# Reordering an attention prologue, its handover to the expert products, and the change of layer in a fused kernel

## What was changed

The entries are the same but for two: `load_qk` becomes `load_q` and `load_k`, and `scores` no longer stands for the exponential as well, which gets an entry `exp` of its own. The rest is order. (1) q of tile 1 is loaded ahead of v of tile 0, q a tile further ahead than k, and v, the sinks, the gate and the first weights stand behind the first groups. (2) `prep_q` and `prep_k` of tile T+1 stand before the scores of a group of tile T instead of behind them. (3) The exponentials of heads 0 and 1 stand before the first turn of the group before, those of heads 2 and 3 behind it. (4) In step 0 the left-over pieces have fixed places. (5) In `turning` the sums of pair 1 stand behind P4 and its block instead of before P4; in `turned` the pieces of pair 2 stand later.

```diff
 def attention_order():
-        weights = {4: ("sum_up", 0), 9: ("split_dn", 0, 0), ...
+        others = {1: [("load_v", 2), ("load_up", 0)], 2: [("load_sinks", 0)], 3: [("load_gate",)],
+                  4: [("load_dn", 0), ("sum_up", 0)], 9: [("split_dn", 0, 0)], 10: [("split_dn", 0, 1)],
+                  11: [("load_up", 1)], 12: [("load_dn", 1)], 14: [("sum_up", 1)]}
...
         for c, (T, g) in enumerate(groups):
-            heads4 = [("scores", T, HG * g + j) for j in range(HG)]
-            if g == 0 and T:
-                heads4.insert(2, ("rinv", T - 1))
-            order.append(tuple(heads4))
-            if g == 0 and T + 1 < NT:
-                order.append((("prep_q", T + 1),))
-            elif later:
+            if T + 1 < NT:
+                if g == 0:
+                    order.append((("prep_q", T + 1), ("load_q", T + 3)))
+                elif g == NG - 1:
+                    order.append((("prep_k", T + 1), ("load_k", T + 2)))
+            for j in range(HG):
+                if j == 2 and g == 0 and T:
+                    order.append((("rinv", T - 1),))
+                order.append((("scores", T, HG * g + j),))
+            if c == 0:
+                order.append((("general",),))
+            exps = [("exp", T, HG * g + j) for j in range(HG)]
+            order.append(tuple(exps[0:2]))
+            if later:
                 order.append(later.pop(0))
             if c >= 1:
-                order += turn_pieces(*groups[c - 1])
-            if g == NG - 1 and T + 1 < NT:
-                order.append((("prep_k", T + 1), ("load_qk", T + 2)))
-            elif later:
+                one, two = turn_pieces(*groups[c - 1])
+                order += [one, (exps[2],), two, (exps[3],)]
+            else:
+                order.append(tuple(exps[2:]))
+            if later and T + 1 == NT:
+                order.append(later.pop(0))
+            order += [(load,) for load in others.get(c, [])]
+            if c >= 2:
+                order += value_pieces(*groups[c - 2])
+            if later and T + 1 < NT:
                 order.append(later.pop(0))
             if g == 0 and T:
                 order += row_pieces(T - 1)
-            if c in weights:
-                order.append((weights[c],))
-            if c >= 2:
-                order += value_pieces(*groups[c - 2])
...
+        return order, {"P1": turns + [(("rinv", NT - 1),)], "P5": ahead + [one[0]], "P2": rows + [one[1]] + last,
+                       "P6": [one[2]], "P7": [one[3]], "P3": [two[0]], "P4": [two[1]], "D0": [two[2]], "D1": [two[3]]}
 def plan_attention():
-        plan.extend([("prep_q", 0), ("prep_k", 0), ("load_qk", 1), ("load_v", 1), ("load_sinks", 0), ("load_gate",),
-                     ("load_v", 2), ("load_up", 0), ("load_dn", 0), ("general",)])
+        plan.extend([("prep_q", 0), ("prep_k", 0), ("load_k", 1), ("load_q", 2), ("load_v", 1)])
 def plan_experts(rest):
+            def opening():
+                for j, k in ((1, None), (5, None), (2, 0), (6, None), (7, 3), (3, 1), (4, 2)):
+                    plan.append(("P", n, j))
+                    tail(f"P{j}")
+                    if k is not None:
+                        plan.append(("parts", n, k))
+                for t in range(4):
+                    plan.append(("D", n, t))
+                    if t < 2:
+                        tail(f"D{t}")
 def turning(b1):
-                stages = (1, 5, 0, 1, 2, 2, 3, x2[0][0], 6, x2[0][1], 4, 5, 7, x2[0][2] + x2[1][0], 3, x2[1][1], 4)
+                stages = (1, 5, 0, 1, 2, 2, 3, x2[0][0], 6, x2[0][1], 4, 5, 7, x2[0][2] + x2[1][0], 3, 4, x2[1][1])
-                blocks_at = {4: 0, 12: 3, 15: 1, 16: 2}
+                blocks_at = {4: 0, 12: 3, 14: 1, 15: 2}
 def turned(b1):
-                stages = (1, x2[1][2], 5, 0, x2[2][0], 2, 1, x2[2][1], 6, 2, x2[2][2], 7, 3, 3, 4, 4, 5)
+                stages = (1, x2[1][2], 5, 0, 2, 1, x2[2][0], 6, 2, x2[2][1], 7, 3, x2[2][2], 3, 4, 4, 5)
 def sp(raw):
-            load_qk(0)
+            load_q(0)
+            load_k(0)
+            load_q(1)
             load_v(0)
```

More of the change, by code:

```diff
@@ L101, in attention_order @@
         order, later = [], []
-        weights = {4: ("sum_up", 0), 9: ("split_dn", 0, 0), 10: ("split_dn", 0, 1), 11: ("load_up", 1), 12: ("load_dn", 1),
-                   14: ("sum_up", 1)}
+        others = {1: [("load_v", 2), ("load_up", 0)], 2: [("load_sinks", 0)], 3: [("load_gate",)],
+                  4: [("load_dn", 0), ("sum_up", 0)], 9: [("split_dn", 0, 0)], 10: [("split_dn", 0, 1)],
+                  11: [("load_up", 1)], 12: [("load_dn", 1)], 14: [("sum_up", 1)]}
         for j in range(4):
-            weights[5 + j] = ("split_up", 0, j)
+            others[5 + j] = [("split_up", 0, j)]
         def turn_pieces(T, g):
@@ L147, in attention_order @@
                 order += row_pieces(T - 1)
-            if c in weights:
-                order.append((weights[c],))
-            if c >= 2:
-                order += value_pieces(*groups[c - 2])
[L153 to L159, removed]
+        one, two = later, []
+        turns, ahead, rows = turn_pieces(*groups[-1]), value_pieces(*groups[-2]), row_pieces(NT - 1)
+        assert len(one) == 4
+        later = two
+        last = value_pieces(*groups[-1])
+        return order, {"P1": turns + [(("rinv", NT - 1),)], "P5": ahead + [one[0]], "P2": rows + [one[1]] + last,
+                       "P6": [one[2]], "P7": [one[3]], "P3": [two[0]], "P4": [two[1]], "D0": [two[2]], "D1": [two[3]]}
     plan = []
     def plan_attention():
-        plan.extend([("prep_q", 0), ("prep_k", 0), ("load_qk", 1), ("load_v", 1), ("load_sinks", 0), ("load_gate",),
-                     ("load_v", 2), ("load_up", 0), ("load_dn", 0), ("general",)])
+        plan.extend([("prep_q", 0), ("prep_k", 0), ("load_k", 1), ("load_q", 2), ("load_v", 1)])
         order, rest = attention_order()
@@ L204, in spot, with tail @@
                     plan.extend(pieces.pop(0))
[L206 to L209, removed]
+            def tail(spot):
+                for piece in rest[spot]:
+                    plan.extend(piece)
+            def opening():
[8 more added lines that the diff above has]
+                        tail(f"D{t}")
             def regular():
@@ L213, in regular @@
                 fill()
-                tail(3)
                 spot(True)
@@ L218, in regular @@
                 tile(0)
-                tail(1)
                 plan.append(("P", n, 2))
@@ L232, in regular @@
                 plan.append(("P", n, 7))
-                tail(2)
                 tile(3)
@@ L273, in turned @@
                 x2 = [turned_x(1, b1, i) for i in range(HALF)]
-                stages = (1, x2[1][2], 5, 0, x2[2][0], 2, 1, x2[2][1], 6, 2, x2[2][2], 7, 3, 3, 4, 4, 5)
-                downs = (3, 6, 9, 12, 14, 16)
-                blocks_at = {6: 0, 12: 3, 14: 1, 16: 2}
+                stages = (1, x2[1][2], 5, 0, 2, 1, x2[2][0], 6, 2, x2[2][1], 7, 3, x2[2][2], 3, 4, 4, 5)
+                downs = (3, 5, 8, 11, 14, 16)
+                blocks_at = {5: 0, 11: 3, 14: 1, 16: 2}
                 for k, one in enumerate(stages):
@@ L292, in plan_experts @@
                 turned(ends[n - 1])
+            elif n:
+                regular()
             else:
-                regular()
+                opening()
             plan.extend(work)
@@ L578, in sp, with load_q, load_k @@
             e = Engine(raw)
-            def load_qk(T):
-                b, i = divmod(T, QT)
+            def load_q(T):
                 if T >= 2:
                     e.wait_ge(pe_q, T - 1)
-                raw.dma_start(q_raw[T % 2][:, :, :], heads_last(q, b, i)).then_inc(q_in[T % 2], 16)
+                raw.dma_start(q_raw[T % 2][:, :, :], heads_last(q, *divmod(T, QT))).then_inc(q_in[T % 2], 16)
+            def load_k(T):
                 if T >= 1:
                     e.wait_ge(pe_k, T)
-                raw.dma_start(k_raw[:, :, :], heads_last(k, b, i)).then_inc(k_in, 16)
+                raw.dma_start(k_raw[:, :, :], heads_last(k, *divmod(T, QT))).then_inc(k_in, 16)
             def load_v(T):
@@ L596, in sp @@
             raw.dma_start(words[:, 1, :], window.broadcast_to([P, 2])).then_inc(words_in, 16)
-            load_qk(0)
+            load_q(0)
+            load_k(0)
+            load_q(1)
             load_v(0)
             for what, *n in plan:
-                if what == "load_qk" and n[0] < NT:
-                    load_qk(n[0])
+                if what == "load_q" and n[0] < NT:
+                    load_q(n[0])
+                elif what == "load_k" and n[0] < NT:
+                    load_k(n[0])
                 elif what == "load_v" and n[0] < NT:
@@ L863, in pe_general @@
             with e.If(flag != 0):
-                e.wait_ge(act_q, 1)
+                e.wait_ge(act_q, 2)
                 e.wait_ge(dve_k, 1)
+                e.wait_ge(dve_scores, HG)
                 for n in range(B * H):
@@ L1009, in act @@
```

(2 more changed lines are left out.)

## The computation

```python
def attention(q, k, v, n_sink=4, window=128):            # 2 x 8 heads x 768 x 64
    scores = np.matmul(q, k.transpose(0, 1, 3, 2)) / np.sqrt(64)
    keep = (pos_k < n_sink) | ((rel >= 0) & (rel < window))   # rel = pos_q - pos_k
    scores = np.where(keep, scores, -1e9)
    a = np.exp(scores - scores.max(-1, keepdims=True))
    a /= a.sum(-1, keepdims=True) + 1e-9
    return np.matmul(a, v)
def moe(x, w_gate, w1, w2):                              # x 1536 x 512, 8 experts of 1024
    P = np.exp(x @ w_gate - (x @ w_gate).max())
    for _ in range(8):
        P /= P.sum(1, keepdims=True) + 1e-9
        P /= P.sum(0, keepdims=True) + 1e-9
        P *= 1536 / 8
    return sum(P[:, e:e+1] * (np.maximum(x @ w1[e], 0) @ w2[e]) for e in range(8))
def last(x, w_in, w_out):                                # 512 -> 2048 -> 512
    return np.maximum(x @ w_in, 0) ** 2 @ w_out
```

## Baseline

| | before |
|---|---|
| time, median of 3 runs (range) | 1436.93 us (1436.01 to 1438.12) |
| profiled execution: time / span | 1437.0 / 1435.2 us |
| granted TensorE clock, mean of the span | 0.994 |
| PE busy (matmul) | 1389.2 us, 97% |
| DVE, ACT, POOL busy | 786.5, 519.1, 500.8 us |
| chain that ended last, share by engine | PE 91%, DVE 4%, ACT 2%, DMA 1%, POOL 1% |

### Profiler output for the unedited kernel

One profiled execution on the slowest core, in us unless ns is written; L12 is line 12 of the kernel. 1 busy time (PEld: TensorE's weight loads), 2 busy tenths in 40 slices (PEclk: granted clock), 3 DMA queues, 4 the chain that ended last, 5 costly groups with the idle time before them and its releaser, 6 DMA issues.

```text
span 1435.2 us, 19493 instructions
## 1 busy us (share of the span) xinstructions
PE 1389.2 (97%) x7303; PEld 1224.0 (85%) x7303; DVE 786.5 (55%) x1515; ACT 519.1 (36%) x1152; POOL 500.8 (35%) x499
## 2 busy tenths in 40 slices
PE   5888899999999999999999999999999999999998
PEld 4666689889888988888888898898889888888887
DVE  4776366555555455455545545555554565566665
ACT  3766343333333333332333333333333344433321
POOL 3454343372432332342233233223323253442310
PEclk9999999999999999999999999999999999999999
DMA  5241010100110010011111111001111010110102
GB/s 121 67 115 28 15 45 30 45 30 30 33 42 30 30 44 31 30 44 31 30 32 43 30 30 45 30 30 36 38 30 30 15 45 15 45 45 30 31 0 88
DMA packets 72595, 55.92 MB, mean 39 GB/s; under 512 B 40240, under 2 KB 60720, under 8 KB 72496
## 3 DMA queue, kind: packets, MB, share of 16 engines
q1 hardware_dynamic: 72496, 54.62, 13.0%
HBM read 51.46 MB, written 3.15 MB: 38 GB/s over the span
## 4 chain that ended last, share of the span: by engine, by line
PE 91%; DVE 4%; ACT 2%; issue 1%; DMA 1%; SPq 1%; POOL 1%; DVEq 0%; ACTq 0%
PE bank L809 46%; PE bank L788 40%; PE bank L684 1%; PE bank L658 1%; PE bank L717 1%; DVE prob L1270 1%; PE bank L693 1%; POOL x_lo L1456 1%; PE bank L726 1%; ACT prob L1014 1%; PE bank L744 1%; DVE r_row L1130 0%; DVE rinv L1124 0%; DMA q_raw<-in_q 0%; SPq L609 0%
## 5 line engine op out<-in xcount | busy, mean ns | idle before, releaser
L1217 DVE SCALAR_TENSOR_TENSOR acc<-bank,gate,acc 128x512 f32<-128x512 f32 x336 | 251.9, 750 | 376.9 <-PE bank L809 376.7
L809 PE MATMUL bank<-dn_hi,hid_hi 128*128 128x512 f32 x960 | 374.6, 390 | 7.8 <-issue 4.1
L809 PE MATMUL bank<-dn_hi,hid_lo 128*128 128x512 f32 x960 | 381.8, 398 | 0.0
L788 PE MATMUL bank<-x_hi,up_hi 128*128 128x384 f32 x1120 | 378.2, 338 | 2.9 <-POOL x_lo L1456 2.0
L809 PE MATMUL bank<-dn_lo,hid_hi 128*128 128x512 f32 x960 | 379.8, 396 | 0.0
L788 PE MATMUL bank<-x_lo,up_hi 128*128 128x384 f32 x1120 | 377.9, 337 | 0.0
L788 PE MATMUL bank<-x_hi,up_lo 128*128 128x384 f32 x1120 | 375.2, 335 | 0.0
L989 ACT ACTIVATE hid_hi<-part 128x384 fp32r<-128x384 f32 x192 | 100.8, 525 | 387.7 <-DVE part L1185 387.7
L788 PEld LDWEIGHTS bank<-x_hi,up_hi 128*128 128x128 f32 x1120 | 211.2, 189 | 26.7 <-ACT part L974 5.1
L788 PEld LDWEIGHTS bank<-x_lo,up_hi 128*128 128x128 f32 x1120 | 211.2, 189 | 20.9
L809 PEld LDWEIGHTS bank<-dn_hi,hid_lo 128*128 128x128 f32 x960 | 180.3, 188 | 38.4
(11 more groups left out here) (129 smaller groups left out, 1080.5 us busy)
## 6 DMA issues: line engine op xcount, KB each, us to landing
up_raw<-in_moe_w SPq DMA_DIRECT2D x32, 512.0 KB, 3.4
dn_raw<-in_moe_w SPq DMA_DIRECT2D x32, 512.0 KB, 3.6
up_raw<-in_moe_w_in SPq DMA_DIRECT2D x8, 512.0 KB, 3.6
dn_raw<-in_moe_w_out SPq DMA_DIRECT2D x8, 512.0 KB, 3.5
q_raw<-in_q SPq DMA_DIRECT2D x12, 256.0 KB, 4.3
k_raw<-in_k SPq DMA_DIRECT2D x12, 256.0 KB, 3.1
v_t<-in_v SPq DMA_DIRECT2D x12, 256.0 KB, 3.9
out<-acc SPq DMA_DIRECT2D x12, 256.0 KB, 2.0
```

What stands on the lines that cost most here:

```text
L788: i = raw.matmul(dst[:, 0:N], w[:, a, c, :], moving[:, m, c, :], start=(first and c == 0 and p == 0), stop=(c == 1 and p == 2), skip_group ...
L809: ins = raw.matmul(bank[D_BANKS[d % 2]][:, :], hid[:, 2 * j + half, cut], w[:, j, :], start=(j == 0 and p == 0), stop=(j == 1 and p == 2))
L1217: raw.scalar_tensor_tensor(acc[:, T, :], src, gate[:, T, x:x + 1], acc[:, T, :], ALU.mult, ALU.add).then_inc(dve_y, 1)
```

## Expected

The prediction took TensorE to bound the kernel nearly everywhere, with only its idle or lower-clock time to win back. Its terms of 5, 6, 2 and 7 us sum to 20 us, giving 1417 us, between 1407 and 1430.

## On the chip

| | before | after |
|---|---|---|
| time, median (range) | 1436.47 us (1435.47 to 1438.12) | 1416.87 us (1416.38 to 1420.11) |
| profiled execution: time / span | 1437.0 / 1435.2 us | 1417.36 / 1415.6 us |
| PE idle in the span (span less busy) | 46.0 us | 33.5 us |

What follows compares the result with a forecast made beforehand.

Steps and rivals of the forecast that it cites:

- The start: Start of the kernel: a transpose waits 6.0 us for q of tile 2; issuing q earlier wins 5 us.
- The steady part of attention: Steady attention: waits for row reciprocals and ScalarE's copies of the turn and q, 10.4 us; 6 us of it goes.
- Step 0: Handover from attention: idle time and low clock cost another 3.4 us; chain of last x tiles stays; 2 us won.
- The change of layer: Change of layer: gaps of 2.9 and 4.1 us plus 5.1 us of clock; sums of x moved behind win 7 us.
- The other side, 1442 us: Last layer's first product: late x pieces, two 5 us gaps; with worse attention bank order about 1442 us; slower: 0.09.

## Afterwards

### Why the prediction hit the time, and which of its terms were wrong

The forecast was 1417 us (1407 to 1430) and 1416.87 us came out. The main cause is the one that it named: TensorE's work is the same in both kernels, and the 19.6 us are idle time (12.5 us) and time at a lower clock (7.1 us) that the new order took away in three places, at the start (5.9 us), in step 0 (8.8 us) and at the change of layer (9.2 us), less 4.1 us that attention lost. That the total came out to 0.1 us was luck: the four terms, 5, 6, 2 and 7 us, met the sum because errors cancelled. Attention, forecast to gain 6 us, lost 4.1, and step 0, forecast to gain 2, gained 8.8.

- **The start, 5 us forecast, 5.9 us measured.** The size was right by luck. The prediction read the wait of 6.0 us as that for q of tile 2, held up by loads issued ahead of it; it is that for the very first tile, and it stays. The one that went is the second, of 3.4 us. Up to the first scores of tile 2 TensorE stood idle for 11.0 us instead of 14.7, and the other 2.1 us are shorter matmuls (see the last section). With the old order of the loads alone the kernel took 1423.48 us, 6.6 us more, and these scores came 4.9 us later.
- **The steady part of attention, 6 us gain forecast, 4.1 us lost. This is the step that failed.** The waits that were counted, for the row reciprocals (4.7 us), ScalarE's copy of the turn (3.8 us) and that of q (1.9 us), did go, to 0.3 us in all. What was not costed is that the diff also moves the pieces of x: it makes room for two in a group instead of one, the second right behind the normalisation of the same tile. VectorE then stands idle for 1.4 to 1.7 us until GpSimd has the tile, its sums of x run beside GpSimd's work and take up to 1.5 us each, and the scores, the logits and TensorE wait behind them: 9.3 us for the logits' copy, 3.3 us for the tile, 1.1 us without a name. So idle time there did not fall but rose, from 12.4 to 14.2 us, and behind the two longest waits the granted clock fell (to 0.59 and 0.56 at 88 to 92 us, to 0.50 at 130 to 132 us), which is the rest of the loss: busy time rose from 92.4 to 94.7 us. With this second place alone taken out the kernel took 1408.65 us, 8.2 us less, and the same stretch 99.7 us instead of 108.9, 8.2 us of it idle. So the split of the exponentials and the early turns of q and k are worth about 5 us (104.8 - 99.7), near the forecast; a second move hid them.
- **Of those two, the split is needed.** With the pieces of x later and the four exponentials together again the kernel took 1412.76 us, and that stretch 104.4 us, about as much as before: TensorE then waits 8.4 us for ScalarE's copy of the turn.
- **Step 0, 2 us forecast, 8.8 us measured.** The term was undersized. The prediction looked at 145 to 155 us alone and held that the chain of the last tiles of x fixes the rest. Between the first product and the gate transpose the kernel before waited 1.4 us for the tile, 3.3 us for the logits, 0.5 us for a part and 2.0 us for the low part of x, and lost some 3.4 us to clocks of 0.60 and 0.72. Spread over the products, the pieces mostly find their inputs ready: idle time in the step fell from 7.1 to 1.9 us and busy time by 3.6 us. With the old places in step 0 alone the kernel took 1427.48 us, and the step 33.4 us instead of 25.6.
- **The change of layer, 7 us forecast, 9.2 us measured.** The mechanism was right and the share that goes was set too low. VectorE made the sums of x in front of the low part of the hidden block that the next down product reads; with both steps of the change of layer in their old order the kernel took 1427.3 us, with the same two waits of 2.9 and 4.1 us, the same fall of the clock, and 304.0 us instead of 294.5 from the first transposes of x to the end. Idle time in that stretch fell by 5.5 us and busy time by 3.7 us. The prediction's 5.1 us for the clock counted the 0.83 over idle time too; over the 7.1 and 15.9 us that TensorE was busy in its rows it comes to 3.9 us, so nearly all of the clock's cost went. Moving the sums of the second pair of tiles behind the last block product (P4) takes both gaps away; with the pieces of the third pair at their old, earlier places two new waits of together 3.5 us appear at the transposes (1421.7 us, whose interval overlaps that of the change while none of its runs reaches the change's).
- **The other side, 1442 us.** The prediction's way to a slower kernel was that the late pieces of x starve the first product of the last layer. They did not: TensorE's waits there are 0.7, 0.5 and 0.4 us.

What stays open: the separate worth of turning q and k ahead was not tried apart from the split; and without the second place for pieces of x, TensorE still waits 7.2 us behind VectorE's copy of the turn, which was not taken further.

### What to carry to other kernels

Where one list sets the order of several in-order engines, ask of every entry that moves what it now stands in front of on each engine, not only which wait it was moved for: the piece that waits for another engine's result (here a sum behind a GpSimd add) belongs well behind that result, and behind the entry that feeds the bottleneck. Here it was enough for the first that the sums stand behind the next group's scores: VectorE then no longer waited for GpSimd. And after a change of several parts, measure between marks that stand in both traces: a total that fits to 0.1 us hid one term of the wrong sign that was worth 8 us more.

### What the runs showed of the hardware that was not expected

- **VectorE beside GpSimd.** A sum of x with two SBUF inputs takes 0.42 us alone and 1.49 us while GpSimd's split of the same tile runs (82.08 to 83.52 us): it ends 0.3 us after GpSimd does. A sum that reads one input from PSUM is not slowed: at 1129.05 us of the kernel after, VectorE's `part<-bank,part` of 128x384 takes 0.56 us in the middle of a GpSimd split that runs from 1128.85 to 1131.40 us, and none of its 240 records is longer than that. The Trainium skill says of the first case in "SBUF — State Buffer", "Who interferes with whom": a VectorE instruction with two SBUF inputs contends with a GpSimd instruction that reads SBUF. The trace agrees, with 0.42 against 1.49 us.
- **The clock.** Behind waits of 3.7 and 2.9 us in attention the granted clock fell (0.59 and 0.56 from 88 to 92 us; 0.50 from 130 to 132 us, the 1.2 GHz level), and the eight records of one group's scores took 2.18 us there instead of 1.19; behind waits of 1.3 and 1.5 us earlier (at 60.8 and 74.3 us) it stayed at 1.00. The length of a wait alone does not decide it: with the old loads the same wait of 2.9 us is followed by a clock of 1.00 and scores of 1.19 us (134.65 us), and with the exponentials together the clock is 0.53 and 0.62 from 84 to 88 us, though no wait of TensorE before it in attention was longer than 1.6 us. In the first 30 us the durations are of the long kind while the column says 1.00: in the kernel before the scores of 64x256 at 27.88 us took 2.08 us, in the kernel after the same at 23.25 us took 1.14. There the column does not show what the rows show, and a part of the gain at the start is that TensorE's matmuls took their short time earlier.
- **Executions differ by such dips.** The kernel after and that with step 0 as before have the same list up to step 0; they reached it at 135.43 and 138.10 us, with the same waits and granted clocks of 0.91 against 0.83 (80 to 100 us) and 0.86 against 0.72 (130 to 140 us). A difference of 2 to 3 us between single traces of these kernels is no evidence while the clock falls behind some of their waits.
